# An attention and mixture-of-experts kernel on one core: gate weights loaded early and placed by copies, value blocks dealt 6-5-3-4, and the first half of expert 0's weights split while attention ends

## The chip, the core and the metric

The kernel runs on one core of a Trainium2 chip. That core has a matrix engine (TensorE, PE in the profile; its weight loads are shown apart as PEld), a vector engine (VectorE, DVE), a scalar engine (ScalarE, ACT), a general engine (GpSimd, POOL) and a sync engine (SP) that mostly issues transfers. The engines run side by side and wait for one another through semaphores. SBUF is the working memory of 128 partitions, PSUM holds what TensorE writes, and DMA queues move data between memory and SBUF. The metric is the time on the device in microseconds (us), the median of several runs. Lower is better.

## What is computed

Attention with a learned bias on distance, then a mixture of experts in which each token goes to one expert, then a dense layer of three matrices whose maximum is taken:

```python
scores = scale * np.matmul(q, k.transpose(0, 1, 3, 2))          # 4 batches, 8 heads, 576 rows, 64 wide
x = (psi_rel / psi_i)[..., None]; h = np.maximum(x @ w1 + b1, 0.0); bias = h @ w2
attn = softmax(scores + bias); x = np.matmul(attn, v)           # then heads side by side: 2304 x 512
logits = x @ w_gate + modality_bias[modality_id]                # w_gate 512 x 8
e_idx = np.argmax(logits, axis=1)
for e in range(E):                                              # 8 experts, 512 -> 1024 -> 512
    h = np.maximum(x[mask] @ w1[e], 0.0)
    out[mask] = gate_w[mask, None] * (h @ w2[e])
h = np.maximum(np.maximum(x @ w1, x @ w2), x @ w3)              # 512 -> 768
return h @ w_out
```

## The kernel before

The kernel is two blocks of code, one after the other. All engines meet between them (line L267).

**Attention** (`build_attention`) starts with a bias stage of 36 steps, in which VectorE makes hidden values (L153), TensorE sums them (L212), ScalarE evacuates the sums (L183) and SP stores them to a table in memory (L135) and later loads tiles of it back (L453, L456). Then `heads_loop` runs over 8 heads. A head has two halves, u = 0 and 1, each for a pair of batches, called a half-head here. A half-head has five steps s = 0 to 4. In step s TensorE computes the scores of the *next* step (L626, for the last tile L618), then multiplies a part of the *previous* half-head's probabilities by its values (L648). Which of the 18 value blocks belong to which step is written in a table: `VALUES = {0: range(0, 5), 1: range(5, 10), 2: range(10, 15), 3: range(15, KEY_BLOCKS)}`, which is 5, 5, 5 and 3. VectorE adds the bias and takes row maxima (`add_bias`, L722, twice in steps 0 to 3, once for the last tile) and transposes probabilities (L734). ScalarE takes the exponentials (L771). TensorE's next scores overwrite the PSUM that `add_bias` reads, so they wait for it. In step 3 TensorE also turns the finished output (`outputs`, L660) with `turn_gate`, a tensor that holds the gate weights, an identity and the gate weights again for every head; so one matmul gives the turned output and the gate logits. ScalarE copies both out (`copy_output`, L798 to L807) and GpSimd adds the logits and scales the rows (L542 to L555).

Keys and queries are split in two parts: ScalarE rounds a near part (L777, L781), GpSimd subtracts it for the rest (L530, L534). Every SP transfer stands in one queue in program order: after the bias stage come values of u = 0, keys and queries of head 1, the identity (L491) and the two gate loads (L493, L494) into `turn_gate`, then values of u = 1. TensorE waits for all three of these (`pe.wait_ge(turn_gate_in, 48)`, just ahead of `heads_loop`), though it reads `turn_gate` for the first time in head 1.

Weights of the experts come in chunks of 128 x 512 and are split in the same way. The second half of expert 0 is split during attention. Of its first half (8 chunks), SP loads four into `weight_stage` while attention ends (L521).

**Mixture of experts** (`build_moe`). At its start ScalarE rounds the 8 first-half chunks of expert 0 (L1289), GpSimd subtracts (L1234), and SP reloads the four stage buffers as they come free (L1183) before it loads the 16 chunks of expert 1 (L1187, L1190). At the same time VectorE runs the routing, a long chain of small instructions (L1541 to L1594) that ends in the row numbers of the first tiles. GpSimd then gathers rows with them (L1228), and TensorE turns tile after tile through the experts (L1396, L1411, L1429, L1445) and then the dense layer (L1490, L1507) to the end.

Of the kernel before, what the change touches and what calls it, by code (L numbers as in the profile page):

```python
# [16 lines left out]
ALU = mybir.AluOpType  # L17
# [7 lines left out]
P = 128  # L25
# [236 lines left out]
def build_attention(nc, q, k, v, w1, b1, w2, bias_flat, identity_dram, routing, x_dram, x_stored, x_tok, x_tok_at, stage, early_weights, near_done, w2_done, first_weights, stage_in, w_gate):  # L262
# [4 lines left out]
    with ExitStack() as ctx:  # L267
# [14 lines left out]
        turn_gate = sb("turn_gate", [P, HEADS, TURNED + EXPERTS])  # L282
        gate_raw = sb("gate_raw", [P, FULL, 2 * EXPERTS])
# [4 lines left out]
        q_raw = [sb(f"q_raw{u}", [P, Q]) for u in range(2)]  # L288
        k_raw = [sb(f"k_raw{u}", [P, SEQ]) for u in range(2)]

        v_raw = [sb(f"v_raw{u}", [P, 2, KEY_BLOCKS, DH]) for u in range(2)]
        kT = [[sb(f"kT{u}{c}", [P, SEQ], F32R) for c in range(2)] for u in range(2)]
        qT = [[sb(f"qT{u}{c}", [P, Q], F32R) for c in range(2)] for u in range(2)]

        bias = sb("bias", [P, JB, SEQ])

# [9 lines left out]
        turn_gate_in = sem("turn_gate_in")  # L306
# [18 lines left out]
        VALUES = {0: range(0, 5), 1: range(5, 10), 2: range(10, 15), 3: range(15, KEY_BLOCKS)}  # L325
# [123 lines left out]
        def _(sp):  # L449
# [69 lines left out]
            for n in range(SHORT_RING):  # L519
                sp.wait_ge(w2_done, SHORT_RING + n + 1)  # L520
                sp.dma_start(stage[:, n, :], first_weights[n]).then_inc(stage_in[n], 16)  # L521
            store_rows(sp, HEADS - 2, 1)
            store_rows(sp, HEADS - 1, 0)
            store_rows(sp, HEADS - 1, 1)

        @block.gpsimd
        def _(pool):
# [47 lines left out]
            routing["load"](pool)  # L575
            for u in range(2):
# [24 lines left out]
        def _(pe):  # L601
# [95 lines left out]
            pe.wait_ge(turn_gate_in, 48)  # L697
# [10 lines left out]
        def _(dve):  # L708
# [49 lines left out]
            invert(HEADS - 1, 1)  # L758

        @block.scalar  # L760
        def _(act):
# [1107 lines left out]
```

## Time and profile before

| | us |
|---|---|
| median of 3 runs | 1003.21 (1001.22 to 1010.38) |
| the profiled execution, time | 1001.86 |
| its span, first to last instruction | 1000.1 |
| TensorE busy | 883.5 (88%) |
| VectorE busy | 542.8 (54%) |
| ScalarE busy | 340.8 (34%) |
| GpSimd busy | 342.8 (34%) |
| mean granted TensorE clock | 0.947 of full |

Busy time is summed over the span; a share says nothing of which engine is waited for at a given place. The bias stage lies at 0 to 60 us, the heads up to 350, the routing up to 373, and experts and dense layer fill the rest.

### The profile page before, as it was taken

The numbers are of one execution on the slowest core, as the hardware profiler recorded it, in microseconds if no ns is written. First come the engines' busy times: TensorE is split into PE (matmuls) and PEld (weight loads), VectorE is DVE, ScalarE is ACT, GpSimd is POOL, SyncE is SP. The second block draws the span as 40 slices with busy tenths as digits, with TensorE's granted clock in tenths as the row PEclk, the third lists the DMA queues.
The fourth block names the chain that finished last, engine by engine and source line by source line (L and its number), as shares of the span: only waits on it lengthen the run. The fifth ranks groups of instructions, "written<-read, shape, count | busy, mean of one in ns | idle before, by whom it ended". The sixth has DMA issues, their size and how long they took to land.

```text
span 1000.1 us, 24922 instructions
## 1 busy us (share of the span) xinstructions
PE 883.5 (88%) x9749; PEld 761.4 (76%) x9749; DVE 542.8 (54%) x996; ACT 340.8 (34%) x750; POOL 342.8 (34%) x352
## 2 busy tenths in 40 slices
PE   6925888878887718999999999999999999999998
PEld 3414666767676617888888888888999999999997
DVE  7936878888788286444444476445433232333331
ACT  6934566676766351332000122124201111111100
POOL 0404766232422268875000366367520202010100
PEclk9975989899899858999999999999999999999999
DMA  4785676766676188655000255255320101000001
GB/s 151 260 239 128 174 209 181 192 180 185 160 188 162 28 266 289 212 173 175 25 22 22 72 165 185 72 158 151 120 71 1 58 8 46 18 32 1 32 1 32
DMA packets 73408, 121.08 MB, mean 121 GB/s; under 512 B 28696, under 2 KB 32808, under 8 KB 71288
## 3 DMA queue, kind: packets, MB, share of 16 engines
q1 hardware_dynamic: 50296, 74.20, 25.7%
q10 hardware_dynamic: 17616, 30.27, 10.1%
q0 software_dynamic: 5424, 15.58, 4.9%
q8 instruction: 54, 0.88, 0.4%
q14 instruction: 18, 0.15, 0.0%
HBM read 93.12 MB, written 26.90 MB: 120 GB/s over the span
## 4 chain that ended last, share of the span: by engine, by line
PE 55%; POOL 3%; DVE 2%; DMA 1%; ACT 1%; issue 1%; ACTq 0%; POOLq 0%
PE moe_banks L1490 20%; PE moe_banks L1411 12%; PE moe_banks L1445 12%; PE moe_banks L1507 7%; POOL slots L1218 3%; PE moe_banks L1429 2%; PE moe_banks L1396 1%; DMA x_tok<-in_moe_w_out 1%; PE moe_banks L1473 1%; DMA x_behind<-x_rows_by_tile,source 1%; DVE slots L1641 0%; POOL far_weights L1218 0%; ACT x_tok L1338 0%; ACT slots L1316 0%; DVE in_lane L1579 0%
## 5 line engine op out<-in xcount | busy, mean ns | idle before, releaser
L1218 POOL TENSOR_TENSOR slots<-x_tok,slots 128x512 fp32r<-128x512 f32 (+1 forms) x116 | 140.8, 1253 | 154.8 <-ACT slots L1316 154.6
L1490 PE MATMUL moe_banks<-yT,slots 128*128 128x384 f32 x1080 | 193.2, 334 | 0.1
L1490 PEld LDWEIGHTS moe_banks<-yT,slots 128*128 128x128 f32 x1080 | 187.9, 188 | 0.9 <-ACT best L1346 0.4
L1316 ACT CAST slots<-x_tok 128x512 fp32r<-128x512 f32 (+1 forms) x116 | 68.0, 602 | 248.4 <-PE moe_banks L1411 126.2
L1411 PE MATMUL moe_banks<-slots,xT 128*128 x600 | 145.8, 399 | 2.4 <-DVE xT L1616 0.9
L771 ACT ACTIVATE probs<-probs,negmax 128x576 f32<-128x576 f32 x144 | 110.7, 769 | 91.9 <-DVE negmax L722 91.2
L1445 PE MATMUL moe_banks<-slots,hT 128*128 x600 | 140.3, 389 | 0.6 <-POOL slots L1218 0.6
L722 DVE CUSTOM_DVE_ANT_0 probs<-s_ps,bias 128x576 f32<-128x576 f32 x144 | 103.3, 750 | 67.9 <-PE s_ps L626 45.1
L1411 PEld LDWEIGHTS moe_banks<-slots,xT 128*128 128x128 f32 x600 | 112.5, 191 | 26.7 <-issue 3.5
L626 PE MATMUL s_ps<-kT,qT 64*128 64x288 f32 x768 | 75.9, 335 | 63.4 <-DVE negmax L722 36.2
L1445 PEld LDWEIGHTS moe_banks<-slots,hT 128*128 128x128 f32 x600 | 112.6, 188 | 24.2 <-issue 0.8
L626 PEld LDWEIGHTS s_ps<-kT,qT 64*128 64x128 f32 x768 | 60.1, 208 | 81.2 <-DVE negmax L722 45.9
L648 PE MATMUL o_ps<-pT,v_raw 32*64 32x160 f32 (+1 forms) x4608 | 109.3, 319 | 6.3 <-issue 4.1
L734 DVE STREAM_TRANSPOSE pT<-probs 128x576 f32<-128x576 f32 x144 | 103.8, 755 | 1.0 <-ACT probs L771 1.0
L648 PEld LDWEIGHTS o_ps<-pT,v_raw 32*64 32x64 f32 x4608 | 88.4, 143 | 18.0 <-issue 13.7
L1732 DVE TENSOR_TENSOR best<-best,moe_banks 128x384 f32<-128x384 f32 x36 | 20.0, 554 | 131.8 <-PE moe_banks L1490 127.1
L1265 POOL DMA_INDIRECT out<-o,out_row_of x15 | 14.7, 982 | 198.4 <-ACT o L1353 198.4
L1507 PE MATMUL moe_banks<-wo,u 128*128 128x512 f32 x324 | 76.5, 393 | 0.0
L1507 PEld LDWEIGHTS moe_banks<-wo,u 128*128 128x128 f32 x324 | 60.1, 188 | 12.2
L1346 ACT COPY best<-moe_banks 128x384 f32<-128x384 f32 x33 | 15.9, 482 | 152.4 <-PE moe_banks L1490 152.4
L1636 DVE COPY y<-moe_banks 128x512 f32<-128x512 f32 x25 | 17.3, 692 | 92.4 <-PE moe_banks L1445 92.4
L1621 DVE TENSOR_SCALAR h<-moe_banks 128x1024 f32<-128x1024 f32 x25 | 30.6, 1225 | 53.7 <-PE moe_banks L1411 53.7
(167 smaller groups left out, 996.1 us busy)
## 6 DMA issues: line engine op xcount, KB each, us to landing
x_tok<-in_moe_w ACTq DMA_DIRECT2D x96, 256.0 KB, 3.0
v_raw<-in_v SPq DMA_DIRECT2D x64, 288.0 KB, 5.4
bias_table<-staged SPq DMA_DIRECT2D x36, 296.0 KB, 3.4
bias<-bias_table SPq DMA_DIRECT2D x32, 288.0 KB, 3.6
result_rows<-y SPq DMA_DIRECT2D x25, 256.0 KB, 2.5
q_raw<-in_q SPq DMA_DIRECT2D x16, 320.0 KB, 3.7
k_raw<-in_k SPq DMA_DIRECT2D x16, 288.0 KB, 3.1
x_rows_by_tile<-x_tok SPq DMA_DIRECT2D x16, 288.0 KB, 3.2
```

The lines of the kernel that those rows point to most:

```text
L626: last = nc.tensor.matmul(s_ps[:, slot, half, 0:HALF], qT[u][a][lanes, s * P:(s + 1) * P], kT[u][c][lanes, keys], start=(n == 0), stop=ends)
L648: last = nc.tensor.matmul(o_ps[b * DH:(b + 1) * DH, a, columns], v_raw[u][lanes, b, c, :], pT[u][lanes, tiles, c * HIDDEN:(c + 1) * HIDDEN ...
L722: nc.vector.tensor_tensor_reduce(probs[:, step, b * SEQ:(b + 1) * SEQ].rearrange("p (a j) -> p a j", a=2), s_ps[:, slot, :, 0:HALF], bias[ ...
L734: nc.vector.transpose(pT[u][:, turned_tile(s, b), :], probs[:, step, b * SEQ:(b + 1) * SEQ]).then_inc(turned, 1)
L771: nc.scalar.activation(row, row, ACT.Exp, bias=negmax[:, 2 * step + b:2 * step + b + 1], scale=-1.0, accum_out=sums[:, u, tile:tile + 1]). ...
L1218: nc.gpsimd.tensor_tensor(rest, raw(n, rows), near.bitcast(F32), ALU.subtract).then_inc(part_done(e, part)[0], 1)
L1316: nc.scalar.copy(near, raw(n, rows)).then_inc(near_done, 1)
L1411: return nc.tensor.matmul(h_ps[:, side, :], xT[t % 2][:, a, d * P:(d + 1) * P], weights(parity, b, d * FF + side * BANK), start=first, sto ...
L1445: last = nc.tensor.matmul(y_ps, hT[:, a, f * P:(f + 1) * P], weights(parity, b, 2 * PER_W + f * MODEL), start=(f == 0 and n == 0), stop=(f ...
L1490: last = nc.tensor.matmul(u_ps[m], final_weight(far, slots, m, d, a, f), yT[:, c, d, :], start=(d == 0 and k == 0), stop=(d == KD - 1 and ...
L1507: last = nc.tensor.matmul(o_ps[j], u[:, c, f, j * P:(j + 1) * P], wo[:, a, f, :], start=(f == 0 and k == 0), stop=(f == KF2 - 1 and k == 2))
L1621: nc.vector.tensor_scalar(h[:].rearrange("p (a f) -> p a f", a=2), h_ps, 0.0, None, ALU.max).then_inc(h_done, 1)
```

## The change

- The gate weights are loaded once, contiguously, into a new tensor `gate_w` during step 8 of the bias stage. GpSimd copies its two parts into `turn_gate` after it has issued the loads of the routing tables. The two direct loads are gone.
- TensorE's wait for the identity and the placed weights stands at the end of the first head.
- The value blocks are dealt 6, 5, 3, 4 to the steps.
- The first half of expert 0 is split inside the attention block: ScalarE rounds four chunks ahead of the last `store_output`, one between it and the last `copy_output`, and three behind; VectorE subtracts; SP reloads the stage between the last two stores of rows. Keys, queries and bias moved to the end of attention's memory, where these results are written over them. The same work is gone from the second block.

```diff
-        VALUES = {0: range(0, 5), 1: range(5, 10), 2: range(10, 15), 3: range(15, KEY_BLOCKS)}
+        VALUES = {0: range(0, 6), 1: range(6, 11), 2: range(11, 14), 3: range(14, KEY_BLOCKS)}
...
+                if s == 8:
+                    sp.dma_start(gate_w[:], w_gate).then_inc(gate_w_in, 16)
...
-                    sp.dma_start(turn_gate[:, :, 0:GATE], w_gate[:, :, 0:GATE]).then_inc(turn_gate_in, 16)
-                    sp.dma_start(turn_gate[:, :, TURNED:], w_gate[:, :, GATE:]).then_inc(turn_gate_in, 16)
...
             store_rows(sp, HEADS - 1, 0)
+            for n in range(SHORT_RING, HALF_LOADS):
+                sp.wait_ge(w1_done, n - SHORT_RING + 1)
+                sp.dma_start(stage[:, n % SHORT_RING, :], first_weights[n][0]).then_inc(stage_in[n % SHORT_RING], 16)
             store_rows(sp, HEADS - 1, 1)
...
             routing["load"](pool)
+            pool.wait_ge(gate_w_in, 16)
+            nc.gpsimd.tensor_copy(turn_gate[:, :, 0:GATE], gate_w[:, :, 0:GATE])
+            nc.gpsimd.tensor_copy(turn_gate[:, :, TURNED:], gate_w[:, :, GATE:]).then_inc(gate_placed, 1)
...
+                if first:
+                    pe.wait_ge(turn_gate_in, 16)
+                    pe.wait_ge(gate_placed, 1)
...
             pe.wait_ge(bias_sems["evacuated"], BIAS_STEPS)
-            pe.wait_ge(turn_gate_in, 48)
             pe.wait_ge(zeroed, 1)
...
             invert(HEADS - 1, 1)
+            for n, (_, near, rest) in enumerate(first_weights):
+                dve.wait_ge(near_done, HALF_LOADS + n + 1)
+                nc.vector.tensor_tensor(rest, stage[:, n % SHORT_RING, :], near.bitcast(F32), ALU.subtract).then_inc(w1_done, 1)
...
+            def first_nears(chunks):
+                act.wait_ge(scored[0], STEPS * unit(HEADS, 0))
+                act.wait_ge(biased[0], STEPS * unit(HEADS, 0))
+                for n in chunks:
+                    act.wait_ge(stage_in[n % SHORT_RING], 16 * (n // SHORT_RING + 3))
+                    nc.scalar.copy(first_weights[n][1], stage[:, n % SHORT_RING, :]).then_inc(near_done, 1)
...
             copy_output(HEADS - 1, 0)
+            first_nears(range(SHORT_RING))
             store_output(HEADS - 1, 1)
+            first_nears(range(SHORT_RING, SHORT_RING + 1))
             copy_output(HEADS - 1, 1)
+            first_nears(range(SHORT_RING + 1, HALF_LOADS))
...
-            for n, (rows, near, rest) in enumerate(half_group(0, 0)):
-                pool.wait_ge(near_done, near_before(0, 0) + n + 1)
-                nc.gpsimd.tensor_tensor(rest, stage[:, n % SHORT_RING, :], near.bitcast(F32), ALU.subtract).then_inc(w1_done, 1)
```

The order of instructions shows three places. On SP, behind the bias stage, the kernel before has these rows (the first are the last bias tile and the values of u = 0):

```order
L456 DMA bias<-bias_table 64x576 x2
L398 DMA v_raw<-in_v 32x2304 x4
L404 DMA k_raw<-in_k 128x576
L405 DMA q_raw<-in_q 128x640
L491 DMA turn_gate<-identity 128x8x128
L493 DMA turn_gate<-in_moe_w_gate 128x8x16
L494 DMA turn_gate<-in_moe_w_gate 128x8x8
L398 DMA v_raw<-in_v 32x2304 x4
```

The changed kernel has, at the same place:

```order
L458 DMA bias<-bias_table 64x576 x2
L400 DMA v_raw<-in_v 32x2304 x4
L406 DMA k_raw<-in_k 128x576
L407 DMA q_raw<-in_q 128x640
L495 DMA turn_gate<-identity 128x8x128
L400 DMA v_raw<-in_v 32x2304 x4
```

The two strided gate loads have left this place; one load of 128x192 stands in the bias stage instead. On ScalarE, where attention ends, the kernel before has `copy_output` of half-head (7, 0), `store_output` of (7, 1), `copy_output` of (7, 1), and then the second block:

```order
L803 COPY x_tok<-s_ps 128x4x64 x2
L807 COPY x_tok<-s_ps 64x64 x2
L785 COPY out_T<-o_ps 128x4x4x32
L789 COPY out_T<-o_ps 64x64 x2
L798 COPY gate_raw<-s_ps 128x64
L799 COPY gate_raw_shared<-s_ps 128x8
L803 COPY x_tok<-s_ps 128x4x64 x2
L807 COPY x_tok<-s_ps 64x64 x2
L267 UNCONDITIONAL_BRANCH
L1285 UNCONDITIONAL_BRANCH
L1289 CAST slots<-weight_stage 128x512 x8
```

The changed kernel has there:

```order
L820 COPY x_tok<-s_ps 64x64 x2
L848 CAST slots<-weight_stage 128x512 x4
L798 COPY out_T<-o_ps 128x4x4x32
L802 COPY out_T<-o_ps 64x64 x2
L848 CAST slots<-weight_stage 128x512
L811 COPY gate_raw<-s_ps 128x64
L812 COPY gate_raw_shared<-s_ps 128x8
L816 COPY x_tok<-s_ps 128x4x64 x2
L820 COPY x_tok<-s_ps 64x64 x2
L848 CAST slots<-weight_stage 128x512 x3
L267 UNCONDITIONAL_BRANCH
```

The eight casts moved ahead of the meeting of the engines, and the fifth of them now stands ahead of the last `copy_output`. On SP, in the same stretch of the changed kernel, the reload of the stage stands between the last two stores of rows:

```order
L523 DMA weight_stage<-in_moe_w 128x512 x4
L375 DMA x_rows_by_tile<-x_tok 128x9x64 x2
L528 DMA weight_stage<-in_moe_w 128x512 x4
L375 DMA x_rows_by_tile<-x_tok 128x9x64
L267 UNCONDITIONAL_BRANCH
L1201 UNCONDITIONAL_BRANCH
L1205 DMA x_tok<-in_moe_w 128x512 x8
```

Before, the three stores stood together, and the four reloads (L1183) were SP's first work in the second block, ahead of expert 1's chunks.

## Rows read from the trace of the kernel before

**Rows 1.** Timeline around the first head: start us, us, engine, line, operation, [idle before]

```profile
59.71 0.76 ACT L183 ACTIVATE staged<-o_ps,base 128x592 f32<-128x592 f32 x1 [1.76 <-DMA bias_table<-staged]
...
67.28 0.36 SPq L404 DMA_DIRECT2D k_raw<-in_k  x1
...
69.77 5.16 SPq L494 DMA_DIRECT2D turn_gate<-in_moe_w_gate  x1
...
77.77 1.81 PE L626 MATMUL s_ps<-kT,qT 64*128 64x288 f32 x12 [19.61 <-DMA turn_gate<-in_moe_w_gate]
...
91.18 0.66 ACT L777 CAST kT<-k_raw 128x576 fp32r<-128x576 f32 x1
```

**Rows 2.** DMA issues of 56 to 80 us: transfer, queue, count, size, us to landing

```profile
k_raw<-in_k SPq DMA_DIRECT2D x1, 288.0 KB, 6.9
```

**Rows 3.** Timeline: GpSimd's and TensorE's entry into head 1

```profile
105.18 1.66 POOL L534 TENSOR_TENSOR qT<-q_raw,qT 128x640 fp32r<-128x640 f32 x1
...
109.03 1.06 PE L626 MATMUL s_ps<-kT,qT 64*128 64x288 f32 x12
```

**Rows 4.** Windows: stretch, length, busy per engine (instructions), clock, DMA share, GB/s

```profile
97.00:103.00 6.00, 5.73 (x145) 4.79 (x146) 4.37 (x11) 2.16 (x5) 6.00 (x12) 0.64 0.89 255
388.00:500.00 112.00, 111.96 (x547) 93.70 (x547) 51.99 (x58) 28.09 (x46) 65.96 (x54) 1.00 0.52 164
```

**Rows 5.** Timeline of one half-head at full clock, from its step 2 on

```profile
214.18 1.06 PE L626 MATMUL s_ps<-kT,qT 64*128 64x288 f32 x12 [0.83 <-DVE negmax L722]
...
215.17 1.64 PE L648 MATMUL o_ps<-pT,v_raw 32*64 32x160 f32 x80
...
215.45 0.76 DVE L722 CUSTOM_DVE_ANT_0 probs<-s_ps,bias 128x576 f32<-128x576 f32 x1
...
216.74 1.05 PE L618 MATMUL s_ps<-kT,qT 128*128 128x288 f32 x6
...
220.41 1.06 PE L626 MATMUL s_ps<-kT,qT 64*128 64x288 f32 x12 [0.38 <-ACT x_tok L807]
```

**Rows 6.** Timeline: five value blocks of the next half-head, at half clock

```profile
224.28 2.97 PE L648 MATMUL o_ps<-pT,v_raw 32*64 32x160 f32 x80
```

**Rows 7.** Timeline of attention's end on GpSimd and ScalarE

```profile
341.62 1.15 POOL L555 TENSOR_TENSOR x_tok<-x_tok,inv 128x576 f32<-128x576 f32 x1
...
346.55 0.21 ACT L798 COPY gate_raw<-s_ps 128x64 f32<-128x64 f32 x1 [1.59 <-PE s_ps L660]
...
347.93 1.15 POOL L555 TENSOR_TENSOR x_tok<-x_tok,inv 128x576 f32<-128x576 f32 x1
```

**Rows 8.** Waits of the SP queue, 346 to 353 us: total, times, longest

```profile
SPq L267 <- PEq L267: 1.6, 1, 1.6
```

**Rows 9.** DMA issues of 353 to 361 us, columns as in rows 2

```profile
weight_stage<-in_moe_w SPq DMA_DIRECT2D x4, 256.0 KB, 3.0
```

**Rows 10.** The page, costliest groups: a cast of a chunk on ScalarE, mean ns

```profile
L1316 ACT CAST slots<-x_tok 128x512 fp32r<-128x512 f32 (+1 forms) x116 | 68.0, 602 | 248.4 <-PE moe_banks L1411 126.2
```

**Rows 11.** Timeline: GpSimd's first subtraction in the second block

```profile
352.00 1.27 POOL L1234 TENSOR_TENSOR slots<-weight_stage,slots 128x512 fp32r<-128x512 f32 x1 [2.92 <-ACT slots L1289]
```

**Rows 12.** The chain that ended last, 351 to 368 us: start, us, what

```profile
351.81 0.32 DVE at_top L1545
352.15 1.30 DVE key L1547
...
353.81 0.92 DVE chosen L1551
...
357.11 1.34 DVE earlier L1560
...
360.12 1.02 DVE row L1572
...
361.42 1.94 DVE in_lane L1579
...
364.56 1.75 DVE in_lane L1579 x2
```

More of the change, by code:

```diff
@@ L259, in lay_out, with build_attention @@
     return arrays
-def build_attention(nc, q, k, v, w1, b1, w2, bias_flat, identity_dram, routing, x_dram, x_stored, x_tok, x_tok_at, stage, early_weights, near_done, w2_done, first_weights, stage_in, w_gate):
+def build_attention(nc, q, k, v, w1, b1, w2, bias_flat, identity_dram, routing, x_dram, x_stored, x_tok, x_tok_at, stage, early_weights, near_done, w2_done, first_weights, w1_done, stage_in, w_gate):
     with ExitStack() as ctx:
@@ L286, in build_attention @@
         one = sb("one", [P, DH])
-        q_raw = [sb(f"q_raw{u}", [P, Q]) for u in range(2)]
-        k_raw = [sb(f"k_raw{u}", [P, SEQ]) for u in range(2)]
         v_raw = [sb(f"v_raw{u}", [P, 2, KEY_BLOCKS, DH]) for u in range(2)]
-        kT = [[sb(f"kT{u}{c}", [P, SEQ], F32R) for c in range(2)] for u in range(2)]
-        qT = [[sb(f"qT{u}{c}", [P, Q], F32R) for c in range(2)] for u in range(2)]
-        bias = sb("bias", [P, JB, SEQ])
         probs = sb("probs", [P, 2, 2 * SEQ])
@@ L304, in build_attention @@
         out_T = sb("out_T", [P, (FULL + 1) * P])
-        turn_gate_in = sem("turn_gate_in")
+        q_raw = [sb(f"q_raw{u}", [P, Q]) for u in range(2)]
+        k_raw = [sb(f"k_raw{u}", [P, SEQ]) for u in range(2)]
+        kT = [[sb(f"kT{u}{c}", [P, SEQ], F32R) for c in range(2)] for u in range(2)]
+        qT = [[sb(f"qT{u}{c}", [P, Q], F32R) for c in range(2)] for u in range(2)]
+        bias = sb("bias", [P, JB, SEQ])
+        turn_gate_in, gate_w_in, gate_placed = sem("turn_gate_in"), sem("gate_w_in"), sem("gate_placed")
         gate_copied, gate_scaled, gate_added = sem("gate_copied"), sem("gate_scaled"), sem("gate_added")
@@ L1021, in routing_inputs, with build_moe @@
     return inputs
-def build_moe(nc, w, inputs, x_tok, x_tok_at, stage, stage_in, x_dram, x_stored, x_rows, slots, slots_at, near_done, w2_done, far,
+def build_moe(nc, w, inputs, x_tok, x_tok_at, stage, stage_in, x_dram, x_stored, x_rows, slots, slots_at, near_done, w1_done, w2_done, far,
               softmax, route, result_dram, out, base):
@@ L1102, in build_moe @@
         o_ps = [banks[:, n, :] for n in (6, 7, 0)]
-        w1_done = sem("weights_w1_done")
         chunk_in = [sem(f"weights_in{n}") for n in range(HALF_LOADS)]
@@ L1180, in _ @@
         def _(sp):
-            for n in range(SHORT_RING, HALF_LOADS):
-                sp.wait_ge(w1_done, n - SHORT_RING + 1)
-                sp.dma_start(stage[:, n % SHORT_RING, :], half_group(0, 0)[n][0]).then_inc(stage_in[n % SHORT_RING], 16)
             sp.wait_ge(x_stored[0], 16 * HEADS)
@@ L1286, in _ @@
         def _(act):
-            for n, (_, near, _) in enumerate(half_group(0, 0)):
-                act.wait_ge(stage_in[n % SHORT_RING], 16 * (n // SHORT_RING + 3))
-                nc.scalar.copy(near, stage[:, n % SHORT_RING, :]).then_inc(near_done, 1)
             for n, (rows, near, _) in enumerate(half_group(1, 0)):
@@ L1822, in build_program @@
         first = expert_chunks(a['moe_w1'], a['moe_w2'], 0)
-        first_weights = [rows for rows, _, _ in first[:SHORT_RING]]
         x_stored = [sem(f"x_stored{u}") for u in range(PAIRS)]
-        near_done, w2_done = sem("weights_near"), sem("weights_w2_done")
+        near_done, w1_done, w2_done = sem("weights_near"), sem("weights_w1_done"), sem("weights_w2_done")
         late = area(nc, nc.sbuf_base)
@@ L1837, in build_program @@
         slots = nc.alloc_sbuf_tensor_at("slots", [P, 2, SLOT], F32R, offset=base + WORK)
+        first_weights = [(rows, slots[:, slot_of(0), near:near + CHUNK], slots[:, slot_of(0), rest:rest + CHUNK])
+                         for rows, near, rest in first[:HALF_LOADS]]
         early_weights = [(rows, slots[:, slot_of(0), near:near + CHUNK], slots[:, slot_of(0), rest:rest + CHUNK])
@@ L1841, in build_program @@
         build_attention(nc, a['q'], a['k'], a['v'], a['w1'], a['b1'], a['w2'], bias_flat, ident_dram, inputs,
-                        x_dram, x_stored, x_tok, x_tok_at, stage, early_weights, near_done, w2_done, first_weights, stage_in, a['moe_w_gate'])
+                        x_dram, x_stored, x_tok, x_tok_at, stage, early_weights, near_done, w2_done, first_weights, w1_done, stage_in, a['moe_w_gate'])
         far = nc.alloc_sbuf_tensor_at("far_weights", [P, KD * FF2], F32R, offset=x_tok_at + 4 * RING * CHUNK)
@@ L1848, in build_program @@
                    "w_out": a['moe2_w_out']}
-        build_moe(nc, weights, inputs, x_tok, x_tok_at, stage, stage_in, x_dram, x_stored, x_rows, slots, base + WORK, near_done, w2_done,
+        build_moe(nc, weights, inputs, x_tok, x_tok_at, stage, stage_in, x_dram, x_stored, x_rows, slots, base + WORK, near_done, w1_done, w2_done,
                   far, softmax, route, result_dram, a['out'], base)
```

4 lines of the change are left out of this document (2 added, 2 removed).

## The prediction

> **What bounds the kernel now.** I read the chain of waits first, then the waits and the timeline of the stretches that the change touches, then windows for the clock. The kernel has three regimes. Once the experts run, TensorE is never idle: from 388 to 500 us it is busy 111.96 of 112.00 at full clock [rows 4], and the later stretches read alike, so what happens there passes to the end one for one, and any time saved ahead of it should come out at the end. In attention TensorE and VectorE hand a small PSUM area back and forth, so each of the 15 passes over value blocks is worth what the later of the two saves. Between attention and the experts the chain runs through VectorE's routing [rows 12].
>
> The greatest single wait stands ahead of all heads: TensorE sat idle for 19.61 us until the gate load into `turn_gate` had landed, and began its next scores at 77.77 [rows 1]. The load took 5.16 us only to issue, from 69.77 on, behind values, keys and identity in SP's queue. Nothing in the first head reads that tensor.
>
> **Edit 1, the gate weights.** With the wait moved behind head 0, the next thing TensorE waits for is the last evacuation of the bias stage, 59.71 + 0.76 = 60.47 [rows 1]; some 0.1 us for the signal gives a start at 60.55. The gain is 77.77 - 60.55 = 17.2 us. Everything behind it in head 0 keeps its spacing, since the first head ran at half clock anyway: 12 matmuls took 1.81 us [rows 1] where they take 1.06 later [rows 3], and the clock came back only inside 97 to 103 us, where value blocks filled TensorE [rows 4].
>
> What could be late next? ScalarE's rounding of head 1's keys stood at 91.18 and moves to about 74.0; their load was issued at 67.28 and took 6.9 us [rows 1, 2], landing at 74.2. That is 0.2 us late on an engine that next waits for VectorE, so I cost it at nothing; without that cover it is 0.2. The other chain is GpSimd's. It must issue the routing loads, then split head 1's keys and queries, which ended at 105.18 + 1.66 = 106.84, while TensorE asked for them at 109.03: 2.19 us to spare [rows 3]. The two new copies go in just ahead. They are 128 and 64 elements wide; the trace has no such copy, but 576 elements cost 1.15 [rows 7], so two cost between nothing and 2.3 together. I take 0.5, since they are nearer the small end: hidden. At the upper bound 0.1 would show. The new load at step 8 is contiguous and waits for nobody. In the bias stage VectorE is the busy engine, so one more SP issue of about the 0.36 of rows 1 costs nothing; it would cost at most that if SP were late there. The identity stays where it was and is needed only in head 1. Bounds for this edit: 14 us (keys 3 us late, which stalls the exponentials behind them) to 18.9 (TensorE uses the spare time at the entry of head 1). I take 17.2.
>
> **Edit 2, blocks 6-5-3-4.** Five blocks take 1.64 us at full clock [rows 5], so a block is 0.33. In step 2 the values begin at 215.17 and, five long, hold TensorE until 216.74, when the last tile's scores start with no wait. Those scores need only VectorE's first sum, which ended at 215.45 + 0.76 = 216.21 [rows 5]. Three blocks end at 216.15, so the scores can start at 216.26: 0.48 us earlier. The block given to step 3 is free: TensorE waited 0.38 there for ScalarE's copies of x_tok, and one block is 0.33 [rows 5]. The block given to step 0 is free too at full clock: two scores later TensorE still waited 0.83 for VectorE [rows 5]. So 0.48 per pass at full clock.
>
> At half clock it is less. The same five blocks took 2.97 us in the next half-head [rows 6], a block being 0.59, and then the sixth pushes the scores behind it. It costs 0.3 to 0.6 and gives 0.48 back in step 2, between +0.18 and -0.11; I take 0.1 gained. The half-heads of [rows 5] and [rows 6] are one of either sort; such a dip follows the idle stretch between the first two scores in about every other half-head, and the change leaves that stretch alone. Sum: 7.5 x 0.48 + 7.5 x 0.1 = 4.4 us. Bounds: 15 x 0.48 = 7.2 gained, if no dip falls on step 0; 15 x 0.11 = 1.7 lost, if all do and cost the most.
>
> **Edit 3, expert 0's first half.** What it removes: while GpSimd subtracts chunks [rows 11], many of VectorE's routing steps are stretched. `at_top` and `key` have the same shape, yet 0.32 and 1.30 us [rows 12]; the second lies beside GpSimd's subtraction of 352.00 to 353.27. With GpSimd idle I price `key`, `chosen`, `earlier` and `row` at the 0.32 of `at_top`, and the first `in_lane` at half of the later pair's 1.75, 0.88. That saves 0.98 + 0.60 + 1.02 + 0.70 + 1.06 = 4.4 us on the chain [rows 12]. Bounds: 5.0 with one more small step, 3.0 if the shapes explain a third of it. SP's loads of expert 1 also start earlier, off the chain.
>
> The Trainium skill, page SBUF — State Buffer, section SBUF: two separate sides, says that VectorE and GpSimd share a port pair by an exclusive lock, held for a whole instruction, whichever starts first. By that rule the stretch is the rest of GpSimd's subtraction, as `key` at 352.15 ending with it shows; the sum by rule and by rows is the same for the removed work, but it speaks against the added work, as the third rival says.
>
> What it adds: ScalarE's first four casts, 4 x 0.60 [rows 10], fit between `copy_output` of (7, 0) and the wait for the last values. The fifth stands ahead of the last `copy_output`, which began at 346.55 [rows 7], and everything there waits for it: logits, scaling, last store, end of the block. Its chunk can be issued only behind the store of rows (7, 0). GpSimd's scaling for it ended at 341.62 + 1.15 = 342.77 [rows 7], 0.33 later with six blocks ahead of it, plus about 0.4 for the issue: 343.5. It lands 3.0 us later [rows 9], 346.5, and the cast ends at 347.1: the last copy is 0.55 late. Three casts and their subtractions then end at about 347.1 + 1.1 + 1.8 + 0.6 = 350.6 to 351.3, while SP waited 1.6 us behind its last store anyway [rows 8], so the block could end at 351.1 before and now ends at 351.7. I add 0.45 for VectorE and GpSimd being in each other's way: 1.0 us lost. Bounds: 0 (the chunk lands sooner) and 3.0 (third rival). Net 4.4 - 1.0 = 3.4; bounds 0 and 5.0.
>
> **Sum.** The durations are of the profiled execution of 1001.86 us, whose span is 1000.1: it lies 1.35 under the median of 1003.21. 1001.9 - 17.2 - 4.4 - 3.4 = 976.9 us. Against the median that is 2.6% less.
>
> **Rivals.**
> - *The wait is handed on within head 0.* Head 1's keys land later than in the row, or GpSimd's chain takes the 2.3 of its bound and more. For it: both have 2 us of room or less [rows 2, 3]. Against: the slowest loads, the strided ones, are gone. It gives back 3 to 5 us: 980 to 982.
> - *The blocks give nothing.* The dips move onto step 0 in most half-heads. For it: one dip of the two half-heads shown [rows 6]; against: nothing in the change lengthens the idle stretch that precedes them. 976.9 + 4.4 = 981.3, at worst 983.
> - *The subtractions stand in GpSimd's way.* VectorE's eight subtractions have two SBUF inputs, as `key` has; if they hold GpSimd's gate sums and scaling at 347 to 349, each may cost up to 0.6, and the last ones wait behind the scaling of 1.15 [rows 7] and push the end of the block. Up to 3.4 back: 980.3. The lock of the page named above would make it so in both directions.
> - *Slower: the clock stays low.* The first head runs at half clock. At half clock a half-head costs TensorE 18 x 0.26 more for blocks and 5 x 0.75 for scores, 8.4 less the waits of 0.83 and 0.38 that it swallows: 7.2 [rows 1, 3, 5, 6]. From four half-heads held there the gain of 25.0 is gone, from five the kernel is over 1% slower; six give 1020. Against: at half clock blocks and scores fill TensorE without a gap, and that is what brought the clock back inside 97 to 103 [rows 4].
> - *The change doesn't reach its aim.* Some other arrival holds TensorE until near 75 us, say a bias tile: about 976.9 + 15 = 992. Against: no other wait shows in the first head's steps.
>
> **How the numbers follow.** Forecast, 974 to 980: 0.50. Handed-on wait 0.13, blocks 0.12, subtractions 0.13, low clock 0.03, aim missed 0.03. The remaining 0.06 is for all terms at their good bounds: 1001.9 - 18.9 - 7.2 - 5.0 = 970.8. Two of the middling rivals together give 986. The range 970 to 987 leaves out the last two and little else. Within 1% is about what a measurement of this kernel cannot tell from no change: faster 0.94, same 0.03, slower 0.03.
>
> **What would show it.** Edit 1: the wait of 19.61 is gone, the first head's second scores start near 60.6, and head 1 starts near 92. If instead TensorE waits for GpSimd's query rest or ScalarE for k_raw, the first rival holds. Edit 2: the last tile's scores have a wait of some 0.1 for VectorE instead of none; the first step's values show 96 matmuls; half-heads at full clock are 0.48 shorter. Edit 3: `key` at 0.3, the chain from `at_top` to `source` 4.4 shorter; a wait of ScalarE for weight_stage ahead of the last `copy_output`, and the gap from there to the second block. The forecast is wrong if the heads after the first take as long as before, or if TensorE has a new idle stretch over 2 us anywhere ahead of 388.

## The result, and the profile after

The changed kernel takes 979.57 us (median of 10 runs, 978.91 to 985.37) beside 1003.3 for the kernel before in the same session: a ratio of 0.9762, 95% interval 0.9734 to 0.9789. The forecast was 976.9, in a range of 970 to 987. Its profiled execution took 978.31 us with a span of 976.5, against 1001.86 and 1000.1 before, so all that follows is about 23.6 us of span. All runs of the changed kernel were in the chip's fast state; one run of the experiment e3_half, at 2234 us, was in the slow one and is left out of its ratio.

The page of the kernel after, its head, three of its engine rows and three rows of its costliest groups (busy us, mean ns of one, idle time before them and what ended most of it):

```profile
span 976.5 us, 24926 instructions
...
PE 880.8 (90%) x9749; PEld 758.2 (78%) x9749; DVE 543.9 (56%) x1004; ACT 340.7 (35%) x750; POOL 334.0 (34%) x346
...
L1421 PE MATMUL moe_banks<-slots,xT 128*128 x600 | 145.0, 398 | 4.4 <-ACT slots L1326 3.1
...
L656 PE MATMUL o_ps<-pT,v_raw 32*64 32x160 f32 (+1 forms) x4608 | 108.5, 315 | 8.7 <-issue 6.8
```

The wait of 19.61 is gone from every list. Two idle times have grown: 8.7 us ahead of the value blocks, 6.8 of it with no releaser (6.3 and 4.1 on the page of the kernel before), and 4.4 ahead of the first expert layer, 3.1 of it ended by a cast of ScalarE (2.4 in all before). Both come back below.

Where the gain stands, place by place, in us from the start of the span. The last column is the shift of each place:

| place | before | after | shift |
|---|---|---|---|
| second scores of head 0 | 77.77 | 59.82 | -17.95 |
| first scores of head 1 | 109.03 | 93.45 | -15.6 |
| last gate matmuls of attention | 345.06 | 323.94 | -21.1 |
| last copy of gate logits on ScalarE | 346.55 | 327.26 | -19.3 |
| `source` on VectorE | 366.72 | 342.75 | -24.0 |
| second hidden tile of the experts | 387.81 | 362.42 | -25.4 |
| third hidden tile of the experts | 400.32 | 377.18 | -23.1 |
| end of the span | 1000.1 | 976.5 | -23.6 |

So the gain doesn't grow steadily. It is given back in three places: inside head 0, at attention's last copy, and between the second and the third hidden tile. TensorE's timeline of the kernel after in head 0 (start us, us, line, [idle before <- what ended it]), answering to [rows 1, 3]:

```profile
59.82 1.05 PE L634 MATMUL s_ps<-kT,qT 64*128 64x288 f32 x12 [1.40 <-ACT staged L183]
...
82.66 1.02 PE L656 MATMUL o_ps<-pT,v_raw 32*64 32x160 f32 x37
85.60 1.06 PE L656 MATMUL o_ps<-pT,v_raw 32*64 32x160 f32 x43 [1.91 <-issue]
...
89.63 0.75 PE L656 MATMUL o_ps<-pT,v_raw 32*64 32x160 f32 x19
91.78 1.73 PE L656 MATMUL o_ps<-pT,v_raw 32*64 32x128 f32 x45 [1.41 <-issue]
93.45 1.81 PE L634 MATMUL s_ps<-kT,qT 64*128 64x288 f32 x12
```

The start is where the forecast put it, 0.7 us early. But two runs of value matmuls, one of 80 and one of 64, now stand broken in two, and what ended the wait is "issue": the engine waited for nothing that the profile shows. Before, this part had one such break, of 0.64.

One half-head of the kernel after at full clock, TensorE's timeline, for [rows 5]:

```profile
222.35 1.05 PE L634 MATMUL s_ps<-kT,qT 64*128 64x288 f32 x12 [1.79 <-DVE negmax L732]
223.33 1.91 PE L656 MATMUL o_ps<-pT,v_raw 32*64 32x160 f32 x96
...
228.65 1.05 PE L634 MATMUL s_ps<-kT,qT 64*128 64x288 f32 x12 [0.84 <-DVE negmax L732]
229.63 1.09 PE L656 MATMUL o_ps<-pT,v_raw 32*64 32x160 f32 x48
230.74 1.06 PE L626 MATMUL s_ps<-kT,qT 128*128 128x288 f32 x6
```

96 matmuls stand in step 0 and 48 in step 2, and the last tile's scores start 2.09 after the scores of step 2; before it was 216.74 - 214.18 = 2.56 [rows 5].

ScalarE's timeline at attention's end, answering to [rows 7], and VectorE's first routing steps with the first `in_lane`, answering to [rows 12]:

```profile
320.57 2.18 ACT L848 CAST slots<-weight_stage 128x512 fp32r<-128x512 f32 x4
...
326.62 0.62 ACT L848 CAST slots<-weight_stage 128x512 fp32r<-128x512 f32 x1 [2.78 <-DMA weight_stage<-in_moe_w]
327.26 0.21 ACT L811 COPY gate_raw<-s_ps 128x64 f32<-128x64 f32 x1
```

```profile
332.66 0.31 DVE L1555 TENSOR_TENSOR at_top<-logits,top 128x144 f32<-128x144 f32 x1
333.00 0.31 DVE L1557 TENSOR_TENSOR key<-at_top,const 128x144 f32<-128x144 f32 x1
...
338.00 0.18 DVE L1582 CAST row<-top 128x18 int32<-128x18 f32 x1
...
338.43 0.96 DVE L1589 TENSOR_TENSOR in_lane<-const,lane_of 128x768 f16<-128x768 f32 x1
```

The fifth cast waited 2.78 us for its chunk, and the gate copy stands right behind it. In return `key` takes 0.31 instead of 1.30. Last, GpSimd's and TensorE's timelines around the third hidden tile:

```profile
346.81 1.48 POOL L1246 DMA_INDIRECT x_behind<-x_rows_by_tile,source  x1 [0.30 <-issue]
...
367.53 0.95 POOL L1246 DMA_INDIRECT x_behind<-x_rows_by_tile,source  x1 [0.30 <-issue]
368.49 9.97 POOL L1236 TENSOR_TENSOR slots<-x_tok,slots 128x512 fp32r<-128x512 f32 x8
```

```profile
374.30 0.60 PE L1406 MATMUL moe_banks<-ident_late,x_behind 128*128 128x128 f32 x4
377.18 3.01 PE L1421 MATMUL moe_banks<-slots,xT 128*128 x12 [2.28 <-ACT slots L1326]
```

The gather of 1.48 lies beside VectorE's subtractions. In the kernel before, a gather beside the same subtractions took 0.95 (GpSimd's row, then VectorE's):

```profile
370.47 0.95 POOL L1228 DMA_INDIRECT x_behind<-x_rows_by_tile,source  x1 [0.30 <-issue]
```

```profile
368.58 5.30 DVE L1641 TENSOR_TENSOR slots<-x_tok,slots 128x512 fp32r<-128x512 f32 x8
```

TensorE's rows show the new wait. The third hidden tile belongs to expert 2. Its weights are cast on ScalarE and subtracted on GpSimd in lockstep through a small ring, and GpSimd comes to them only after 19 gathers.

### The profile page after: what moved, and what is told of

Same layout as the page of the kernel before. It is cut to its first block, busy times and chain, and to the rows that moved or that the text cites. A ratio compares the mean times of both kernels' runs of the same rounds, so it can differ in the third digit from the quotient of the medians.

```text
span 976.5 us, 24926 instructions
## 1 busy us (share of the span) xinstructions
PE 880.8 (90%) x9749; PEld 758.2 (78%) x9749; DVE 543.9 (56%) x1004; ACT 340.7 (35%) x750; POOL 334.0 (34%) x346
## 3 DMA queue, kind: packets, MB, share of 16 engines
q10 hardware_dynamic: 17616, 30.27, 10.4%
## 4 chain that ended last, share of the span: by engine, by line
PE 58%; POOL 5%; issue 1%; DVE 1%; ACT 0%; ACTq 0%; POOLq 0%
PE moe_banks L1500 23%; PE moe_banks L1455 12%; PE moe_banks L1421 12%; PE moe_banks L1517 8%; POOL slots L1236 3%; PE moe_banks L1439 2%; POOL x_behind L1246 1%; PE moe_banks L1406 1%; POOL x_tok L1246 1%; PE moe_banks L1483 1%; POOL x_tok L1270 0%; DVE in_lane L1589 0%; ACT x_tok L1348 0%; POOL x_more L1246 0%; ACT slots L1326 0%
## 5 line engine op out<-in xcount | busy, mean ns | idle before, releaser
L1517 PEld LDWEIGHTS moe_banks<-wo,u 128*128 128x128 f32 x324 | 60.1, 188 | 12.2
L1356 ACT COPY best<-moe_banks 128x384 f32<-128x384 f32 x33 | 15.9, 482 | 152.4 <-PE moe_banks L1500 152.4
```

The source lines that it names most:

```text
L1517: last = nc.tensor.matmul(o_ps[j], u[:, c, f, j * P:(j + 1) * P], wo[:, a, f, :], start=(f == 0 and k == 0), stop=(f == KF2 - 1 and k == 2))
```

## The experiments

All ratios are to the kernel before, run on the same chip in the same session; "the split" is the change's third edit (expert 0's first half split in attention's tail).

### Each edit alone

**Gate weights alone** (e1_gate): the new load, the two GpSimd copies and the moved wait, with the old blocks and the old tail.

```diff
-            pe.wait_ge(turn_gate_in, 48)
...
+                if first:
+                    pe.wait_ge(turn_gate_in, 16)
+                    pe.wait_ge(gate_placed, 1)
```

> The kernel before with edit 1 alone (one early load of the gate weights, placed by two copies, TensorE's wait behind head 0). Theory: the wait of 19.61 us goes, TensorE starts its next scores near 60, but in the second half of head 0 its value blocks stand still for about 3 us in all because code for TensorE arrives late while the transfer queues are full, so the time is 1003.3 - 17.9 + 3 = about 988 us. Rival: the standstills come with the six-block step of edit 2; then they are at most 1 us here and the time is about 985.5.

Measured: 989.72, ratio 0.9843 (0.9809 to 0.9878), so some 15.7 us. The interval is wide, 12.2 to 19.2 us; the trace has the second scores at 61.09 and the first scores of head 1 at 93.72, 15.3 earlier than before. TensorE's breaks inside blocks are there without the new blocks, so they don't come from where the sixth block stands:

```profile
86.42 0.79 PE L652 MATMUL o_ps<-pT,v_raw 32*64 32x160 f32 x27 [1.70 <-issue]
...
92.73 1.06 PE L652 MATMUL o_ps<-pT,v_raw 32*64 32x128 f32 x45 [1.55 <-issue]
```

They are not wholly this edit's either. Behind the second scores of head 0 the breaks over 0.5 us come to 0.64, 1.11 and 1.26 us in the three kernels without it (before, e2, e3), and to between 1.1 (e5) and 3.3 us in the ten kernels with it.

**Blocks alone** (e2_blocks):

```diff
-        VALUES = {0: range(0, 5), 1: range(5, 10), 2: range(10, 15), 3: range(15, KEY_BLOCKS)}
+        VALUES = {0: range(0, 6), 1: range(6, 11), 2: range(11, 14), 3: range(14, KEY_BLOCKS)}
```

> The kernel before with edit 2 alone (value blocks 6-5-3-4). Theory: half-heads at full clock last 14.9 instead of 15.4 us, those with a clock dip 15.8 instead of 15.95, in all 3 to 4 us less: about 999.5. Rival: more dips eat it and the time is 1002 to 1004.

Measured: 997.06, ratio 0.9932 (0.9906 to 0.9958), 4.2 to 9.4 us, more than the 3 to 4 that I expected; in the trace its last gate matmuls stood at 340.45, 4.6 earlier than before. Most half-heads, from one first sum of VectorE to the next, took 14.9 (full clock) or 15.8 (with a dip), against 15.3 to 15.4 and 15.9 to 16.0 before.

**The split alone** (e3_half):

```diff
+            first_nears(range(SHORT_RING, SHORT_RING + 1))
             copy_output(HEADS - 1, 1)
+            first_nears(range(SHORT_RING + 1, HALF_LOADS))
```

> The kernel before with edit 3 alone (first half of expert 0 split in attention's end). Theory: the last copy of attention is late by 1.8 us for the fifth chunk, the routing is 4.8 us shorter, and the chain from the row numbers over 19 gathers and 8 subtractions of GpSimd sets when expert 2's first tile starts, so the net gain is about 3 us: 1000. Rival: what counts is TensorE's own chain from the first gather, which gets ahead by more; then the gain is 4.5 to 5 and there is no idle stretch of TensorE ahead of its third tile.

Measured: 1001.97, ratio 0.9968 (0.9945 to 0.9992). `source` started 10.4 after the second block, where it was 15.35, and the wait ahead of expert 2's tile is there too, with nothing else of the change in the kernel:

```profile
399.03 1.19 PE L1415 MATMUL moe_banks<-slots,xT 128*128 x4 [1.55 <-ACT slots L1320]
```

**Gate weights and blocks, no split** (e8_gate_blocks), the complement: the changed kernel's first two edits as above, the old tail.

> The kernel before with the gate weights' early load and the blocks 6-5-3-4, without the split of expert 0's first half in attention's tail (keys, chosen and in_lane stretched again by GpSimd's subtractions, last copy of outputs not held by a cast). It tells what the split is worth beside the other two. Theory: the split gains 4.8 in the routing chain, loses 1.8 at the last copy, and then 1.5 to 2.3 ahead of expert 2's tile, so that only 0.7 to 1.5 reach the end: this kernel takes 980.3 to 981.5 beside the changed kernel's 979.6, and has no standstill over 1 us ahead of expert 2's tile. Rival, the forecast's step (what is gained ahead passes one for one): 983 (3.4 more). If the split costs more than it brings, this kernel is below 979.6.

Measured: 983.07, ratio 0.9800 (0.9760 to 0.9840). The median is the rival's, but the interval holds both theories, and the traces say more. From the last gate matmuls of attention to the third hidden tile, the four kernels without the split took 55.3, 55.7, 55.5 and 56.0 us (before, e1, e2, e8), the two with it 53.2 and 52.5 (after, e3). The two pairs that differ by the split alone, before and e3 (55.26 and 52.53), e8 and after (55.96 and 53.24), give 2.7 us each, and my expected 0.7 to 1.5 was too low: even without it there is some wait at that tile:

```profile
378.48 1.88 PE L1417 MATMUL moe_banks<-slots,xT 128*128 x7 [0.50 <-ACT slots L1322]
```

### What the fifth cast costs

**Tail** (e4_tail, once more as e11_tail_again): the changed kernel with the fifth cast behind the last copy.

```diff
-            first_nears(range(SHORT_RING, SHORT_RING + 1))
             copy_output(HEADS - 1, 1)
-            first_nears(range(SHORT_RING + 1, HALF_LOADS))
+            first_nears(range(SHORT_RING, HALF_LOADS))
```

> The changed kernel with the fifth chunk's cast moved behind the last copy_output. Theory: the copy no longer waits for weights, so logits, routing and everything behind it come 1.0 to 1.8 us earlier: about 978. Rival: VectorE's four subtractions then end later and the block's end stays where it was: no change, 979.6.

Measured: 976.22, ratio 0.9711 (0.9675 to 0.9747), an interval that overlaps the changed kernel's. ScalarE's timeline shows the copy free of the load, 1.49 behind the gate matmuls as in the kernel before, and the casts behind it with a wait of only 0.34:

```profile
325.98 0.21 ACT L811 COPY gate_raw<-s_ps 128x64 f32<-128x64 f32 x1 [1.59 <-PE s_ps L668]
...
327.14 1.14 ACT L848 CAST slots<-weight_stage 128x512 fp32r<-128x512 f32 x2
328.61 1.21 ACT L848 CAST slots<-weight_stage 128x512 fp32r<-128x512 f32 x2 [0.34 <-DMA weight_stage<-in_moe_w]
```

From the last gate matmuls to the third hidden tile it took 51.6, 1.65 less than the changed kernel; 1.33 of wait were left there. That 1.65 is at the upper end. In the four other traces with the fifth cast ahead of the copy (e3, e5, e7, e9) its chunk took 3.4 to 3.7 us to land instead of 4.1, and the copy came 2.63 to 2.76 behind the gate matmuls instead of 3.32, so it was 1.1 to 1.3 late and not 1.8. Against e7_late_stage (below), whose code in this stretch is the changed kernel's, the tail edit brought 1.0.

> The kernel with the tail edit alone, once more, beside the one with both edits on the same chip. It ran at 0.9711 (0.9675 to 0.9747) before. Theory: again 0.970 to 0.973, with 1.0 to 1.5 us of standstill ahead of expert 2's tile. If it is level with the one that has both edits, the gathers' place brings nothing behind the tail edit.

Measured: 980.65, ratio 0.9777 (0.9746 to 0.9808), outside what I expected though the trace was the same (51.7 to the tile, 1.57 of wait). Two sessions of one kernel gave ratios 0.7% apart, so a term of 1 to 2 us can't be read from ratios of different sessions here. It is read from the traces and from kernels of one session.

### What paces the third hidden tile

**Six gathers first** (e5_gathers): GpSimd issues 6 of its 19 gathers, then expert 2's first-half subtractions, then the other 13.

```diff
-            for t in range(UP_FRONT):
-                gather(t)
-            pool.wait_ge(w1_done, 2 * HALF_LOADS)
-            pool.wait_ge(w2_done, 2 * HALF_LOADS)
-            for e in range(2, E):
-                rests(e, 0)
+            EARLY = 6
+            for t in range(EARLY):
+                gather(t)
+            pool.wait_ge(w1_done, 2 * HALF_LOADS)
+            rests(2, 0)
+            for t in range(EARLY, UP_FRONT):
+                gather(t)
+            pool.wait_ge(w2_done, 2 * HALF_LOADS)
+            for e in range(2, E):
+                if e > 2:
+                    rests(e, 0)
```

> The changed kernel with only 6 of GpSimd's 19 gathers ahead of the subtractions for expert 2's first half, and the other 13 behind them. In the changed kernel GpSimd issues 19 gathers (24.6 us) and only then makes the subtractions, and TensorE stands still for 2.28 us (374.90 to 377.18) ahead of the third hidden tile, which is expert 2's. Theory that GpSimd's chain (source, gathers, subtractions) sets this tile, so that what is gained ahead is partly given back here: the subtractions come 13 gathers (some 16 us) earlier, what is then last is ScalarE's cast, the 2.28 goes, and the whole takes some 2.3 less than the changed kernel's 979.6: 976 to 978. Rival, that the weights' loads or ScalarE's casts set it: the standstill stays over 1.5 and the time is within 1 us of the changed kernel's; or it opens again at a later tile, whose gathers are now 1 to 2 us later.

Measured: 984.29, ratio 0.9801 (0.9766 to 0.9836): not faster. GpSimd's timeline, then TensorE's:

```profile
361.42 7.53 POOL L1236 TENSOR_TENSOR slots<-x_tok,slots 128x512 fp32r<-128x512 f32 x6 [8.71 <-ACT slots L1331]
```

```profile
375.65 5.74 PE L1426 MATMUL moe_banks<-slots,xT 128*128 x24
...
399.67 0.79 PE L1460 MATMUL moe_banks<-slots,hT 128*128 x1 [6.04 <-POOL slots L1236]
```

The third tile starts without a wait, as the theory says. But GpSimd stood still for 8.71, since ScalarE's casts for expert 2 come only at 361, and the 13 late gathers pushed the subtractions for its second half, which cost 6.04. **Both small edits** (e6_tail_gathers, six gathers and the tail edit) did the same, with 5.22 of wait at that place.

> The changed kernel with both edits: the fifth cast of expert 0's first half behind ScalarE's last copy of outputs (that alone ran at 0.9711 of the kernel before, with 1.33 us of standstill left ahead of expert 2's tile), and only 6 gathers ahead of expert 2's subtractions. If the two delays are on one chain in turn, as the theory has it, their gains add: about 1.8 (the copy is ready 1.8 earlier and everything behind it follows) plus 2.3 (the standstill), so some 4 under the changed kernel's 979.6: 974 to 976.5, ratio near 0.971. Rival, that both edits remove the same time: no better than the tail edit alone, 976 to 978.

Measured: 982.24, ratio 0.9788 (0.9749 to 0.9826). The gains did not add up, for the reason just seen.

**Thirteen gathers first** (e9_gathers_13: `EARLY = 13` in the diff above; e10_tail_gathers_13: that and the tail edit).

> The changed kernel with 13 of GpSimd's 19 gathers ahead of the subtractions for expert 2's first half, and 6 behind them. With 6 ahead the third hidden tile came 2.2 earlier as wanted (the standstill ahead of it was gone), but GpSimd stood still for 8.71 waiting for ScalarE's first casts for expert 2 (361.4), and the 13 gathers behind made the subtractions for that expert's second half late, so that TensorE stood still for 6.04 ahead of its second layer. 13 gathers last 16.3 and end near 360.3, just ahead of those casts; the other 6 then end near 379, where the second half's subtractions began at 380.2 in the changed kernel. Theory of GpSimd's one queue as the chain: no standstill over 1 us either ahead of tile 2 (2.28 in the changed kernel) or in the second layer, and 2.3 less than the changed kernel: 976.5 to 978. Rival, that something else (the weights' loads, the later tiles' gathers) takes the place: a standstill of 1.5 or more somewhere before 410, and the time within 1 us of the changed kernel's.

> Both small edits: the fifth cast behind ScalarE's last copy of outputs (which alone left a standstill of 1.33 ahead of tile 2), and 13 gathers ahead of expert 2's subtractions. Theory: the standstill of 1.33 goes and the rest of the tail edit stays, 1.3 less than with the tail edit alone and 3 to 4 less than the changed kernel: ratio 0.968 to 0.971 to the kernel before. Rival, one limit behind both: no better than the tail edit alone.

Measured: e9 978.45, ratio 0.9758 (0.9728 to 0.9788); e10 976.60, ratio 0.9739 (0.9710 to 0.9768), beside the tail edit alone at 980.65 in the same session. GpSimd's and TensorE's timelines of e10:

```profile
356.26 0.95 POOL L1245 DMA_INDIRECT x_tok<-x_rows_by_tile,source  x1 [0.30 <-issue]
357.28 10.02 POOL L1235 TENSOR_TENSOR slots<-x_tok,slots 128x512 fp32r<-128x512 f32 x8
367.45 0.96 POOL L1245 DMA_INDIRECT x_tok<-x_rows_by_tile,source  x1 [0.15 <-issue]
```

```profile
371.16 0.60 PE L1410 MATMUL moe_banks<-ident_late,x_behind 128*128 128x128 f32 x4
371.52 5.74 PE L1425 MATMUL moe_banks<-slots,xT 128*128 x24
377.09 5.61 PE L1459 MATMUL moe_banks<-slots,hT 128*128 x24
```

Nothing waits at either place, in both kernels. From the last gate matmuls to the third tile they took 50.5 (e9) and 49.8 (e10), against 53.2 for the changed kernel and 52.6 for e7: 2.1 to 2.7 less, and 2.8 to 3.5. From that tile to the end all four took 599.3 or 599.4. So the mechanism stands in the traces. The times show it less well. e9 was expected at 976.5 to 978, and its ratio is the changed kernel's (0.9758 and 0.9762). The profiled execution of e10 had a span of 970.9, 5.6 under the changed kernel's, but 2.2 of that lie ahead of the last gate matmuls, where the two kernels are the same code; among the seven kernels with that code, this place varied from 321.7 to 325.2. Its interval begins where the expected 0.968 to 0.971 ends. Its median is 4.05 under the tail edit's of that session, where I had expected 1.3 and the traces give 1.9 for the tile (51.7 and 49.8). e10 is the version I would keep, for its traces; that it is faster than the changed kernel is not shown by their ratios, whose intervals overlap.

### The breaks inside the value blocks

**Weights later** (e7_late_stage): SP's four loads of early weights, 1 MB, behind head 1's bias tiles.

```diff
+                if it == 1:
+                    bias_rows(it)
                 for n in range(SHORT_RING):
...
-                bias_rows(it)
+                if it == 2:
+                    bias_rows(it)
```

> The changed kernel with SP's four loads of the first early weights (1 MB, issued at 74.07, first used by GpSimd at 102.56) put behind head 1's bias tiles (about 92.5). In the changed kernel TensorE stands still for 1.91 and 1.41 inside blocks of values at 83.7 and 90.4 with no releaser, each just behind a load of code that began at 82.81 and 89.35, while the transfers move 240 to 350 GB/s. Theory that these loads of code come late since they go through engines full of data: with 1 MB less in the queues from 74 to 92 the two waits shrink together by 1 us or more, the scores of head 1 begin before 92.9 (93.45 now) and the time is 1 to 2.5 less than 979.6. Rival, that a load of code takes its 2 us whatever runs beside it, or that its late start is TensorE's own: both waits stay within 0.3 of 1.91 and 1.41, and the time is within 1 us of the changed kernel's (or worse, should head 2's keys come late).

Measured: 979.83, ratio 0.9766 (0.9730 to 0.9801), the changed kernel's own. TensorE's timeline:

```profile
81.04 1.02 PE L659 MATMUL o_ps<-pT,v_raw 32*64 32x160 f32 x37
84.39 1.06 PE L659 MATMUL o_ps<-pT,v_raw 32*64 32x160 f32 x43 [2.33 <-issue]
...
90.32 1.06 PE L637 MATMUL s_ps<-kT,qT 64*128 64x288 f32 x12 [0.53 <-DVE negmax L735]
```

The first break grew to 2.33 and the second is gone, so that head 1's first scores began at 90.32, before the 92.9 that the theory asked for. But the second break is gone in e4 and e10 too, whose transfers are the changed kernel's. A break of 1.70, at 101.70, came up in head 1, which the changed kernel doesn't have, and by attention's last gate matmuls e7 was 1.7 behind the changed kernel (325.62 and 323.94). The transfers around the first break were hardly thinned, 281 GB/s instead of 272, so this run settles it neither way.

The traces say more. The instruction queue's load of 16 KB began at 82.81 in the changed kernel and TensorE went on at 85.60, 2.79 later. Just ahead of attention's last gate matmuls the DMA engines are empty, and TensorE breaks off all the same. The strip of DMA activity of the kernel before from 342 to 345.2, slices of 0.08 us; its first lone busy slice is the load at 342.57; and the timeline row:

```profile
DMA  0000000600000000000001799999999999999861
...
q8 instruction: 1, 0.02, 1.7%
```

```profile
345.06 1.45 PE L660 MATMUL s_ps<-turn_gate,out_T 128*128 128x144 f32 x10 [1.09 <-issue]
```

345.06 - 342.57 = 2.49, and the load began with the engines empty. At that place the changed kernel has 2.65. All 56 breaks over 0.5 us inside value blocks, in thirteen kernels, end 2.3 to 2.9 after the start of the last load ahead of them. So the time from a load's start to the next matmul hardly grows with the traffic: the theory falls in that form, and the rival (a fixed time per load) fits. Whether full queues make a load *start* later is not shown. What is left of a break is that time less the work TensorE still had. That was 0.87 us in the changed kernel, 1.95 in the kernel before, where the load at 100.78 found scores at half clock (1.75 us for 12) and 53 value matmuls ahead. Why one load starts with more work in hand than another stays open; I didn't try it.

## Why the prediction was right, and where its steps were not

- **Edit 1, start of the scores: right.** Forecast 60.55, measured 59.82, for the last evacuation of the bias stage began at 59.01 instead of 59.71.
- **Edit 1, "everything behind it in head 0 keeps its spacing": wrong.** Two breaks of 1.91 and 1.41 stand there, against 0.64 before, and the -17.95 is -15.6 at head 1. The sum had no term for this; e1_gate alone, whose ratio (12.2 to 19.2 us) can't tell this from the 17.2 that I put, has 15.3 at head 1 and 16.1 at the end in its trace. The result lies inside the bounds of 14 to 18.9, but for another reason than the one the bounds were built on. The two copies of GpSimd took 0.39 and 0.33 (forecast 0.5 together) and were hidden: head 1's rests ended at 88.5, 4.9 ahead of use.
- **Edit 2: right in mechanism and size.** Full-clock half-heads fell by 0.45 (forecast 0.48), those with a dip by 0.15 (forecast 0.1), and about every other one had a dip. From head 1's start to attention's last gate matmuls the shift grew by 5.5, more than 4.4; e2 alone had 4.6 there. The last half-head gave more than its share: its one break was 1.40 in place of 2.35, and it ran less at half clock. The small wait for VectorE in step 2 didn't show: VectorE was ready as the three blocks ended.
- **Edit 3, gain: right.** From the second block to `source` 15.35 became 10.52, 4.8 less against 4.4. `key`, `chosen` and `earlier` fell to 0.2 to 0.3. `row` fell to 0.18, so I had priced it too high at 0.32. `in_lane` fell to 0.96 (forecast 0.88).
- **Edit 3, cost of the fifth cast: mis-sized.** I said 0.55. The chunk's load was issued about when I had it, at 322.52, 2.9 ahead of the moment when the copy was due (forecast 3.05). But it took 4.1 to land where I took 3.0 [rows 9], so the copy came 3.32 behind the gate matmuls instead of 1.49: 1.8 late, and 1.1 to 1.3 in the four other kernels with that cast. The 0.45 for mutual hindrance was 0.15 at the block's end; 0.8 more was lost later, below.
- **"What happens there passes to the end one for one": the step that failed.** I read it off 388 to 500 [rows 4], and took any time saved ahead to come out at the end. But ahead of 400 two chains ran level: TensorE's, and GpSimd's from `source` over 19 gathers to expert 2's subtractions. In the kernel before, TensorE's last work ahead of the third tile ended at 400.29 and ScalarE's eighth cast for it at 400.18. The first chain was relieved by 25.4 at the second hidden tile, the other only by 23.1. From `source` to the third tile it took 34.43 instead of 33.60: two gathers took 1.27 and 1.48 us where most take 0.95. They lie beside VectorE's own subtractions, but so do gathers of 0.95 in the kernel before, and e1_gate and e8_gate_blocks, without the split, have gathers of 1.26 to 1.42 beside them. So what stretched them stays open, and this 0.8 need not belong to the change. I had named a new idle stretch over 2 us as a sign of error, and it came, 2.28.
- **The sum.** By the traces: -15.6 for edit 1, -5.5 for edit 2 and the luck of the last half-head, then 1.8 + 0.15 - 4.8 + 0.8 = -2.0 for edit 3 up to the third tile, and -0.5 behind it: -23.6. Forecast: -17.2, -4.4, -3.4. Two misses of 1.6 and 1.4, against one of 1.1 and the 0.5, left 1.4 us of span; on the medians it is 2.7. That the total came so close is in part luck, since misses of opposite sign met.
- **The rivals.** The handed-on wait in head 0 happened in part, not by keys or GpSimd but by the breaks that follow loads of instructions. The low clock did not: in the kernel after the first 32 us behind the wait had a mean clock of 0.68, and then it came back. The third rival put its loss at the end of the block, where 0.15 came; the stretched gathers lie beside other subtractions of VectorE, which both kernels have.

On the stretched steps the Trainium skill, page SBUF — State Buffer, section SBUF: two separate sides, speaks of a lock of the port pair that either engine can hold against the other. The traces agree in one direction: `key` took 1.30 beside GpSimd's subtraction and 0.31 without it. In the other they are mixed: beside VectorE's subtractions a gather's issue took 1.48 in the changed kernel and 0.95 in the kernel before.

## What to carry to other kernels

- An engine that is never idle later shows only that its own chain isn't waiting. Before counting a gain there one for one, follow the second chain into the same instruction and compare its end with the first's; here they were 0.1 us apart, and 2.1 to 2.7 us of the trace hung on it (e9).
- Moving work into an idle tail is paid for by what stands behind it in that engine's queue: one cast put ahead of a copy made it 1.1 to 1.8 us late, because its load was issued behind two stores and took 3.4 to 4.1 us to land. And in a queue shared by two kinds of work (gathers and subtractions), the place to switch is near the moment when the second kind's first input arrives: of the three tried, 13 gathers first left no wait, 19 left one and 6 left a longer one further on.
- When a long wait is removed, the instruction stream that it hid comes due too.

## What I had not expected of the hardware

- Where a block of value matmuls broke off with no releaser, the next matmul came 2.3 to 2.9 us after the start of a 16 KB load of instructions. With the DMA engines empty it was 2.49 and 2.65, at 272 GB/s of other traffic 2.79. The breaks were up to 3.0 us long (e3_half at 126.22). The kernel before already had such breaks of 2.35 and 1.09 in its last half-head.
- The first scores behind the removed wait ran at full clock (12 matmuls in 1.05 us), with the bias stage's matmuls 1.40 us ahead of them; the next ran at half clock (1.8). In e1_gate, with 2.29 us of idle time ahead, the first already ran at half clock (1.79).
- The same kernel (tail edit) read 0.9711 and 0.9777 in two sessions, each with an interval of about 0.35% either way. Differences of 1 to 2 us needed the trace.
